# Layer 2 of an attention and FFN kernel: seven-product order, eight accumulator banks, squares kept on chip

### Which function is being tuned?

```python
scores = cap * tanh(q @ k.T / 8 / cap)            # 4 batches, 12 heads, 448 tokens, head size 64
attn = softmax(scores) @ v                        # -> x: 1792 tokens x 768
h = x @ w_in                                      # layer 1, 768 -> 2048
g = s * relu(h) ** 2 + b
out = g @ w_out                                   # layer 2, 2048 -> 768
```

### What was edited?

Each of the 14 steps takes the next three of all eight PSUM banks, instead of three banks fixed for each batch pair. The steps are taken in a new order, `ORDER`, in which batch pair 0 runs two to three products ahead of pair 1, so that the products with a bias (0 to 3) and those without are mixed. The weights of products 0 to 2 are split beside layer 1 of the last batch (before: those of product 0), the others during layer 2. The first 8 of the last batch's 16 squares stay on chip, where GpSimd reads them, and are neither stored nor loaded. The sums of `w_out` are all formed ahead of those of the squares, and in layer 2 a combining round has 9 inner steps (before: 8).

```diff
+ORDER = ((0, 0), (1, 0), (2, 0), (0, 1), (3, 0), (1, 1), (4, 0), (2, 1), (5, 0), (3, 1), (6, 0), (4, 1), (5, 1), (6, 1))
+STEPS = len(ORDER)
...
+BANKS = 8
+
+BIASED = 4
...
-COMBINED = ([(-1, k) for k in range(6)] + [(0, k) for k in range(HALF)] + [(-1, k) for k in range(6, HALF)]
-            + [(1, k) for k in range(HALF)])
+W_FIRST = 3
+
+COMBINED = [(pair, k) for pair in (-1, 0, 1) for k in range(HALF)]
...
+        def stays(n):
+
+            return (B - 1) * JT <= n < (B - 1) * JT + HALF
...
+        def b12_place(k):
+
+            return second_sum(1, k) if k < 2 else third_sum(0, k - 2) if k < 2 + ACCS else third_sum(1, k - 2 - ACCS)
+
         def hidden_tile(n):
-            return hidden_sb[:, n % 3, :]
+            return b12_place(n % JT) if stays(n) else hidden_sb[:, nth_out(n) % 3, :]
...
-        def acc(pair, d):
-            return (scores[:, d, :] if pair == 0 else scores[:, ACCS, :] if d == 0 else pv[:, d - 1, :])[:, 0:S]
+        def acc(step, d):
+            return banks[:, (step * ACCS + d) % BANKS, 0:S]
...
-                eng.wait_ge(out_used, HALVES * HALF * (i - W_BUFFERS + 1))
+                eng.wait_ge(out_used, HALF * (ORDER.index((i - W_BUFFERS, HALVES - 1)) + 1))
+
+        def biased(n):
+            return ORDER[n // HALF][0] < BIASED
...
+        def w_at(m):
+
+            i, t = divmod(m, W_STEPS)
+            return (RING + W_STEPS if i < W_BUFFERS else HALF * (ORDER.index((i - W_BUFFERS, HALVES - 1)) + 1) + RING
+                    ) + W_STEPS * t
+
+        def w_steps_at(n):
+            return [m for m in range(W_FIRST * W_STEPS, PRODUCTS * W_STEPS) if w_at(m) == n]
...
                         for j in (k, HALF + k):
-                            n = batch * JT + j
-                            sp.wait_ge(hidden_out[n % 3], 16 * (n // 3 + 1))
+                            if not stays(batch * JT + j):
+                                hidden_stored(batch * JT + j)
...
+                    elif pair == HALVES - 1 and half == 0:
+
+                        sp.dma_start(work_flat[:, 0:S], hidden[j, :, pair * 2 * S:(pair * 2 + 1) * S]
                                      ).then_inc(combine_in, 16)
...
             for j in range(JT):
-                store_hidden((B - 1) * JT + j)
-                if W_STEPS < j <= 2 * W_STEPS:
-                    load_w_out(W_RAW + j - W_STEPS - 1)
-
-                if j % 4 == 1:
-                    combine_store(combined + j // 4)
-                if j % 4 == 2:
-                    combine_load(combined + j // 4 + 1)
-            combined += JT // 4
-            for n in range(RAW, LAST):
-                load_g(n)
-
-                m, off = divmod(n - RAW - RING - 1, W_STEPS)
-                m += W_RAW + W_STEPS
-                if off == 0 and m < W_STEPS * PRODUCTS:
-                    load_w_out(m)
-                if n % HALF == 6 and combined < len(COMBINED):
+                if not stays((B - 1) * JT + j):
+                    store_hidden((B - 1) * JT + j)
+                else:
+                    sp.wait_ge(sq_done, (B - 1) * JT + j + 1)
+                if 2 <= j < W_FIRST * W_STEPS + W_RAW - 1:
+
+                    load_w_out(j + 1)
+                if j >= JT - RING:
+                    load_g(RAW + j - (JT - RING))
+
+                if j % 5 == 1:
                     combine_store(combined)
                     combined += 1
-                if n % HALF == 0 and n > HALF and combined < len(COMBINED):
+                if j % 5 == 2:
+                    combine_load(combined)
+            combine_store(combined)
+            combined += 1
+            for n in range(RAW + RING, LAST):
+                load_g(n)
+                for m in range(W_FIRST * W_STEPS + W_RAW, PRODUCTS * W_STEPS):
+                    if w_at(m - W_RAW) + RAW + 2 == n:
+                        load_w_out(m)
+                if n % 9 == 2 and n > 2 * HALF and combined < len(COMBINED):
+                    combine_store(combined)
+                    combined += 1
+                if n % 9 == 5 and combined < len(COMBINED):
                     combine_load(combined)
...
+            def free_acc(step, d):
+
+                last, d_of = divmod(step * ACCS + d - BANKS, ACCS)
+                if last < 0:
+                    if (step * ACCS + d) % BANKS in (G1, G1 + 1):
+                        pe.wait_ge(relu_done, B * JT)
+                    return
+                i, pair = ORDER[last]
+                nth = pair * ACCS + d_of + 1
+                if i == 0:
+                    pe.wait_ge(p1_copied, nth)
+                elif i == 1:
...
+                    pe.wait_ge(u3_done, nth)
+                else:
+                    pe.wait_ge(c21_done, nth)
...
+                    if i == 0:
+                        nc.scalar.copy(first_sum(pair, d), acc(step, d)).then_inc(p1_copied, 1)
+                    else:
+
+                        act.wait_ge(c11_stored[pair], 16 * ACCS)
+                        nc.scalar.copy(second_sum(pair, d), acc(step, d)).then_inc(p3_copied, 1)
...
             for j in range(JT):
                 rectify((B - 1) * JT + j)
-                if W_STEPS <= j < 2 * W_STEPS:
-                    w_out_high(j - W_STEPS)
-                if 2 * W_STEPS < j <= 2 * W_STEPS + RING:
-                    g_high(j - 2 * W_STEPS - 1)
+                if 1 <= j <= W_FIRST * W_STEPS:
+                    w_out_high(j - 1)
+                if j > JT - RING - 2 and j < JT - 1:
+                    g_high(j - (JT - RING - 1))
...
+                        if pair == 1:
+
+                            dve.wait_ge(combine_done, COMBINED.index((1, 1)) + 1)
+                        nc.vector.tensor_tensor(second_sum(pair, d), first_sum(pair, d), acc(step, d), ALU.add
...
-                        dve.wait_ge(c11_stored[pair], 16 * ACCS)
+                        dve.wait_ge(combine_done, COMBINED.index((1, HALF - 1 if pair else ACCS + 1)) + 1)
                         dve.wait_ge(u2_p3_done, nth)
-                        nc.vector.tensor_tensor(third_sum(pair, d), first_sum(pair, d), acc(pair, d), ALU.add
...
-            for m in range(W_STEPS):
-                w_out_low(m)
-            for n in range(RING):
-                g_low(n)
+            for j in range(JT):
+                if 1 <= j <= W_FIRST * W_STEPS:
+                    w_out_low(j - 1)
+                if j > JT - RING - 2 and j < JT - 1:
+                    g_low(j - (JT - RING - 1))
 
             for n in range(RING, LAST):
-                if w_step_at(n) is not None:
-                    w_out_low(w_step_at(n))
+                for m in w_steps_at(n):
+                    w_out_low(m)
...
+                    b12 = at[1]
+                    if pair == HALVES - 1:
+                        pool.wait_ge(sq_done, (B - 1) * JT + k + 1)
+                        b12 = b12_place(k)
+                    nc.gpsimd.tensor_tensor(at[0], b12, at[0], ALU.subtract).then_inc(combine_step, 1)
                     pool.wait_ge(combine_step, 3 * m + 1)
-                    nc.gpsimd.tensor_tensor(at[1], at[3], at[1], ALU.subtract).then_inc(combine_step, 1)
+                    nc.gpsimd.tensor_tensor(at[1], at[3], b12, ALU.subtract).then_inc(combine_step, 1)
```

More of the change, by code:

```diff
@@ L61 @@
 HALVES = B // 2
-STEPS = PRODUCTS * HALVES
+ORDER = ((0, 0), (1, 0), (2, 0), (0, 1), (3, 0), (1, 1), (4, 0), (2, 1), (5, 0), (3, 1), (6, 0), (4, 1), (5, 1), (6, 1))
+STEPS = len(ORDER)
+assert STEPS == PRODUCTS * HALVES
 LAST = STEPS * HALF
-BIASED = 4 * HALVES * HALF
+BANKS = 8
+BIASED = 4
 RING = CT
@@ L142, in attention_ffn @@
         y_places = [beside[:, CONSTS + u * S:CONSTS + (u + 1) * S] for u in range(2 * QK_SLOTS)]
-        y_places += [turned[:], xt[:], r_sum[:, 0, :], r_sum[:, 1, :], e_sum[:, 1, 0, :], e_sum[:, 1, 1, :]]
-        y_places += [hidden_sb[:, u, :] for u in range(3)] + [v_flat[:, u * S:(u + 1) * S] for u in range(2)]
+        y_places += [turned[:], xt[:], r_sum[:, 0, :]] + [hidden_sb[:, u, :] for u in range(3)]
+        y_places += [r_sum[:, 1, :], e_sum[:, 1, 0, :], e_sum[:, 1, 1, :]] + [v_flat[:, u * S:(u + 1) * S] for u in range(2)]
         y_places.append(e_flat[:, W_RAW * W_TILES * HALF_DM + RAW * S:][:, 0:S])
@@ L208, in attention_ffn @@
         y_done = sem("y_done")
-        p_copied = sem("p_copied")
+        p1_copied = sem("p1_copied")
+        p3_copied = sem("p3_copied")
         u2_done = sem("u2_done")
@@ L324, in free_w_place, with nth_biased @@
             else:
-                eng.wait_ge(out_used, HALVES * HALF * (i - W_BUFFERS + 1))
+                eng.wait_ge(out_used, HALF * (ORDER.index((i - W_BUFFERS, HALVES - 1)) + 1))
+        def biased(n):
+            return ORDER[n // HALF][0] < BIASED
+        def nth_biased(n):
+            return sum(biased(of) for of in range(n + 1))
         def acc_complete(eng, step, d):
@@ L385, in store_hidden, with hidden_stored @@
                 sp.wait_ge(sq_done, n + 1)
```

(123 more changed lines are left out.)

3 lines of the change are left out of this document (2 added, 1 removed).

### What does the profiler show before the change?

How to read it: one execution, slowest core, us unless ns; L and a number is a source line. 1 busy time by engine, 2 the same in 40 slices (tenths; PEclk the granted TensorE clock), 3 DMA queues, 4 the chain that set the end, 5 groups by cost and what they waited for, 6 DMA issues and landing times.

```text
span 598.6 us, 8830 instructions
## 1 busy us (share of the span) xinstructions
PE 587.4 (98%) x3074; PEld 467.9 (78%) x3074; DVE 428.2 (72%) x645; ACT 338.3 (57%) x406; POOL 180.1 (30%) x143
## 2 busy tenths in 40 slices
PE   8999999999999999999999999989999999999997
PEld 4335768677877868868769999979988998999996
DVE  5986999977686869778872033359999889766652
ACT  7985775775575575575652344455545554444430
POOL 0114976303433343434343332333333330000000
PEclk9999999999999999999999999999999999999999
DMA  8432454443545455565445967498898887766532
GB/s 295 154 111 71 120 166 158 133 149 138 191 175 212 163 193 211 208 211 213 165 150 192 350 219 230 178 332 310 306 335 299 279 307 263 225 223 196 173 106 89
DMA packets 63036, 122.71 MB, mean 205 GB/s; under 512 B 6609, under 2 KB 44561, under 8 KB 62993
## 3 DMA queue, kind: packets, MB, share of 16 engines
q1 hardware_dynamic: 62992, 122.16, 59.4%
HBM read 80.97 MB, written 41.16 MB: 204 GB/s over the span
## 4 chain that ended last, share of the span: by engine, by line
PE 61%; DMA 19%; POOL 10%; DVE 3%; ACT 3%; issue 2%; SPq 2%; DVEq 0%; ACTq 0%
PE banks L715 9%; PE banks L717 9%; PE banks L716 9%; DMA work<-hidden_scratch 8%; PE banks L660 8%; DMA t_scratch<-work 7%; PE banks L741 5%; PE banks L743 5%; PE banks L742 5%; PE banks L616 5%; POOL work L1253 2%; POOL work L1249 2%; POOL work L1251 2%; POOL work L1247 2%; DMA work<-w_out 2%
## 5 line engine op out<-in xcount | busy, mean ns | idle before, releaser
L715 PE MATMUL banks<-x_hi,w_hi 128*128 128x448 f32 x384 | 142.6, 371 | 0.0
L717 PE MATMUL banks<-x_hi,w_lo 128*128 128x448 f32 x384 | 140.4, 366 | 0.0
L716 PE MATMUL banks<-x_lo,w_hi 128*128 128x448 f32 x384 | 140.3, 365 | 0.0
L741 PE MATMUL banks<-x_hi,w_hi 128*128 128x448 f32 x336 | 123.7, 368 | 4.8 <-DVE x_lo L1102 4.8
L743 PE MATMUL banks<-x_hi,w_lo 128*128 128x448 f32 x336 | 123.2, 367 | 0.0
L742 PE MATMUL banks<-x_lo,w_hi 128*128 128x448 f32 x336 | 123.2, 367 | 0.0
L907 ACT ACTIVATE hidden_sb<-banks 128x448 f32<-128x448 f32 x64 | 34.8, 544 | 122.0 <-PE banks L717 114.7
L715 PEld LDWEIGHTS banks<-x_hi,w_hi 128*128 128x128 f32 x384 | 72.1, 188 | 20.3 <-issue 14.0
L925 ACT ACTIVATE x_hi<-e,beside 128x448 fp32r<-128x448 f32 x64 | 47.5, 759 | 56.9 <-DMA e<-hidden_scratch 32.6
L901 ACT ACTIVATE e<-e,beside 128x1792 f32<-128x1792 f32 (+1 forms) x48 | 76.2, 1607 | 1.2
L717 PEld LDWEIGHTS banks<-x_hi,w_lo 128*128 128x128 f32 x384 | 72.1, 188 | 6.0
(11 more groups left out here) (110 smaller groups left out, 787.9 us busy)
## 6 DMA issues: line engine op xcount, KB each, us to landing
hidden_scratch<-hidden_sb SPq DMA_DIRECT2D x64, 224.0 KB, 2.1
work<-hidden_scratch SPq DMA_DIRECT2D x32, 448.0 KB, 4.0
t_scratch<-work SPq DMA_DIRECT2D x32, 448.0 KB, 3.2
e<-t_scratch SPq DMA_DIRECT2D x64, 224.0 KB, 4.1
e<-hidden_scratch SPq DMA_DIRECT2D x48, 224.0 KB, 5.3
beside<-q_k SPq DMA_DIRECT2D x23, 448.0 KB, 4.8
work<-w_out SPq DMA_DIRECT2D x16, 384.0 KB, 3.8
s_scratch<-work SPq DMA_DIRECT2D x16, 384.0 KB, 2.9
```

What stands on the lines that cost most here:

```text
L715: nc.tensor.matmul(out, w_hi[:, j, w], x_hi[:, batch % 2, c, :], start=c == 0, stop=False)
L716: nc.tensor.matmul(out, w_hi[:, j, w], x_lo[:, batch % 2, c, :], start=False, stop=False)
L717: last = nc.tensor.matmul(out, w_lo[:, j, w], x_hi[:, batch % 2, c, :], start=False, stop=c == CT - 1)
L741: nc.tensor.matmul(out, w_tile(w_hi_flat, i, k, d), ring(x_hi, n), start=k == 0, stop=False)
```

### How long did it take before?

| What | Value |
|---|---|
| Median time | 599.15 us |
| Profiled execution: time, span | 600.41 us, 598.6 us |
| Busy share of the span: TensorE, VectorE, ScalarE, GpSimd | 98%, 72%, 57%, 30% |
| Granted TensorE clock, mean | 0.999 |
| Layer 2 on TensorE | from 382.9 us to 595.5 us |
| VectorE busy in 400 to 420 us, in 440 to 450 us, in 560 to 570 us | 18.40 of 20, 9.20 of 10, 6.30 of 10 |
| VectorE busy in 320 to 340 us (layer 1 of the last batch) | 0 of 20 |
| Loads that open four successive combining rounds of batch pair 1 start at | 418.94, 432.90, 449.36, 466.31 us |

### What happened to the run time?

Run time went down by 1.1%.

The kernel with the change takes a median of 592.94 us over six runs (592.76 to 594.03), the kernel before 599.07 us in the same set: ratio 0.9893, interval 0.9871 to 0.9914, so 1.1% less time. The profiled execution took 594.03 us (span 592.2 us), 6.4 us less than the profiled one of before.

The account below looks back on a forecast made before the run. TensorE was taken to bound layer 2, held up by VectorE. All or nearly all of the 4.8 us of waits and the restarts, plus some slower pace, would go: 599.15 - 6.3 = 592.8 us, range 590.8 to 596.5.

Parts of the forecast that it names:

- The ceiling of 8 us for layer 2, and 6.3 us of it taken: Layer 2, first to last matmul group: at most about 8 us to gain at 0.608 us a group; 6.3 us forecast.
- The three terms: Parts of layer 2's 8 us: 4.8 us of TensorE waits, about 1 of restarting after them, about 2 of slower pace.
- some of the slower pace: Layer 2: part of the about 2 us lost to groups slower than 0.608 us, after waits, would go.
- The waits come from VectorE: Layer 2: VectorE is full in products 0 to 3, so a late load or addition stops TensorE; four waits, 4.8 us.
- Weights moved and products mixed: Eight weight pieces, about 8 us of VectorE, move into layer 1; biased products mix with unbiased ones, needing one operation, not two.
- The eight banks take the wait on an accumulator's additions out of the step boundary: Layer 2 step boundaries: with eight banks, no wait there for an accumulator's additions; no size of its own given.
- The other side, ten microseconds of late loads: ScalarE's weight splitting in layer 1 and sync-queue combining rounds, both late, stop TensorE 10 us: about 603 us; chance of slower 0.05.

### Why was the prediction right?

**The cause.** Before the change VectorE had too much to do in the products with a bias: from 400 to 470 us it was busy for 64.8 of 70 us, so that what came late stayed late. That, with a late load ahead of the first wait and a late sum ahead of the last, cost layer 2 4.8 us of waits of TensorE and, through a slower pitch after such waits (groups of three matmuls at 0.62 instead of 0.608 us), about 2 us more. With the bias left out of these products, so that VectorE has one operation on an operand instead of two, and six operand loads issued earlier, the order, the banks, the place of the weights and the stores as before, the waits fell to 0.27 us; with the six loads alone 3.5 us of them stayed. The time fell less, to 595.87 us from 599.68, as 184 groups behind the wait that was left ran at the slower pitch. The change itself leaves 0.25 us. It does not take work from VectorE (425 us busy, before 428) but places it better: about 8 us of it moved into layer 1, and from 400 to 470 us VectorE is busy for 61.0 us.

**The ceiling of 8 us for layer 2, and 6.3 us of it taken:** right, with some luck in the last digit. Layer 2 gained 7.7 us in the two profiles (211.8 to 204.2 us), the medians differ by 6.1 us (599.07 to 592.94), and 592.8 us had been forecast. The three terms are all seen: of the 8.1 us that layer 2 took before above the short pitch, 4.8 are waits, 2.0 are pitch and the 1.4 that remain lie around the restarts, for which about 1 had been put down. The forecast let some of the slower pace go, and in the profiles all of it went; on the other hand layer 2 began 1.3 us later in the profile after, a start that scatters by 2 us between kernels. The two work against each other in the total. This table sets the profiles beside each other; a group is three matmuls on one operand, 336 of them make layer 2, and 335 at 0.608 us are 203.7 us. The medians come from three sets of runs, in which the kernel before took 599.07 us (first and last row), 598.4 us (the three rows with loads or weights moved and the old bias, and the change without the early loads) and 599.68 us (the row without bias and the one with all squares stored).

| Kernel | First to last group, us | Waits in layer 2, us | Groups in stretches at 0.62 us | Median, us |
|---|---|---|---|---|
| Before | 211.8 | 4.8 | 164 | 599.07 |
| Before, six operand loads early | 210.9 | 3.5 | 204 | 597.2 |
| Before, weights of three products beside layer 1 | 209.8 | 1.9 | 310 | 599.22 |
| Before, both of these | 206.7 | 1.3 | 34 | 596.5 |
| Before, loads early, no bias in products 0 to 3 | 206.4 | 0.3 | 184 | 595.87 |
| The change without the early loads | 204.7 | 0.7 | 0 | 593.69 |
| The change with all squares stored | 203.7 | 0.0 | 0 | 594.21 |
| The change | 204.2 | 0.3 | 0 | 592.94 |

Each 100 groups at 0.62 us cost 1.2 us. With the weights alone moved, three of the four waits went and the time did not, because all 310 groups behind the one that stayed ran at the longer pitch, 3.7 us. So the part "some of the slower pace" was right in kind, and a wait that stays can cost more through the pitch than by itself; that restarts set the pitch off is seen, why only some do is open.

**"The waits come from VectorE", all four:** not by VectorE alone. Ahead of the first, at 397.8 us, VectorE itself had been idle for 8 us, because the next operands were issued only at 389.9 us, behind a combining round in the sync queue. With six loads issued earlier that wait went, and the time moved by 0.2% (ratio 0.998, interval 0.996 to 1.0). The second and third, near 444 and 458 us, came while VectorE worked without a pause. Ahead of the fourth, at 502.3 us, it had waited 0.6 us for a sum formed by GpSimd and then worked for 15 us without a pause: here late sum and full engine go together, and with VectorE's second operation left out the wait went.

**Weights moved and products mixed:** that the mixing, or what came with it, is needed is shown: with the weights and the loads moved but the old order, 1.3 us of waits and 596.5 us remained (ratio 0.9969, interval 0.994 to 0.9998). That moving the weights is needed is not shown: alone it brought nothing (ratio 0.9997), and the new order without it was not run. How much of what remained is the order and how much the longer spacing of the combining rounds was not separated.

**"The eight banks take the wait on an accumulator's additions out of the step boundary":** no such wait is in the trace before; all four of its waits in layer 2 are for `x_lo`, VectorE's half of an operand. The banks make the new order possible, since three products in a row of one pair would otherwise share three banks; a gain of their own was not tried.

**The other side, ten microseconds of late loads:** ScalarE, splitting weights between the rectifications of layer 1, and the sync queue with its combining rounds could both have been late. It did not come, but its place was well named. With all squares stored TensorE waits 1.0 us in layer 1, behind ScalarE, which waits 8.4 us there for weights. With eight squares kept on chip ScalarE waits 5.8 us there for weights and TensorE not at all; in the time this is not seen (594.21 and 592.94 us in different sets, with ratios of 0.9908 and 0.9893 whose intervals overlap).

### What carries over to other kernels?

A wait is put down to the engine that came last, but ask what that engine did before: here one wait began with a load, two came from an engine that had not paused for 49 and 63 us, and one from a late sum that the same engine could not make good. When a feeding engine has no slack, every lateness reaches the engine that it feeds; look at its busy share in the stretch of the waits (64.8 of 70 us here), not in the whole (72%). Moving part of its work to a stage where it idles brought nothing alone here; whether the rest of the change needs it was not tried. Count the pitch as well as the gaps: a stream that restarts can run 2% slower long after a gap of a quarter of a microsecond, so that removing three waits out of four may bring nothing.

### What did the runs show of the hardware?

**Two pitches at one clock.** The granted clock is 1.00 (2.4 GHz) from 383 to 590 us in the kernel before, yet groups of three matmuls take 0.608 us in some stretches and 0.62 us in others. The longer pitch began only after a restart, once after a wait of 0.27 us, and mostly lasted until the next restart, or to the end. It can also end by itself: in the kernel before, these starts of groups behind the wait at 444.66 us come 0.62 and then 0.60 us apart, with no wait between them.

```profile
455.26 0.37 PE L741 MATMUL banks<-x_hi,w_hi 128*128 128x448 f32 x1
455.88 0.36 PE L741 MATMUL banks<-x_hi,w_hi 128*128 128x448 f32 x1
456.48 0.37 PE L741 MATMUL banks<-x_hi,w_hi 128*128 128x448 f32 x1
```

Other restarts kept 0.608, as the one after 0.25 us in the changed kernel and the one after 1.0 us with the weights and the loads moved in the old order. What decides it stays open. The Trainium skill, "TensorE: Matmul & The Clock Gate", section "Back-to-back issue gap", says that the spacing in a stream of weight loads and matmuls is set by both operations together. Here a weight load takes 188 ns and the spacing is 203 or 207 ns; no run changes one of the two operations alone, so this rule is not tested here.

**VectorE beside GpSimd.** This is the timeline of both engines in the kernel before, around one combining round.

```profile
437.61 0.51 DVE L1097 TENSOR_SCALAR e_sum<-e,beside 128x448 f32<-128x448 f32 x1
438.25 0.63 DVE L1102 TENSOR_TENSOR x_lo<-e_sum,x_hi 128x448 fp32r<-128x448 f32 x1
438.51 1.37 POOL L1247 TENSOR_TENSOR work<-work 128x448 f32<-128x448 f32 x1 [9.89 <-DMA work<-hidden_scratch]
438.80 1.35 DVE L1097 TENSOR_SCALAR e_sum<-e,beside 128x448 f32<-128x448 f32 x1
439.97 1.20 POOL L1249 TENSOR_TENSOR work<-work 128x448 f32<-128x448 f32 x1
440.28 1.37 DVE L1102 TENSOR_TENSOR x_lo<-e_sum,x_hi 128x448 fp32r<-128x448 f32 x1
...
444.32 0.50 DVE L1097 TENSOR_SCALAR e_sum<-e,beside 128x448 f32<-128x448 f32 x1
```

While GpSimd works, VectorE's two operations on an operand take about 1.35 us each instead of 0.51 and 0.63; the four operations of a round cost VectorE some 3 us. So the means of 0.68 and 0.76 us mix two kinds of stretch, and the wait at 444.66 us follows such a round. Added up over the timeline from 383 to 510 us, what VectorE's operand and weight operations take above their short times is, as an estimate, 19 of its 107.4 us. GpSimd's rounds are thus part of what fills VectorE; no run takes them away, so their share in the waits is not shown. The Trainium skill, "SBUF — State Buffer", section "SBUF: two separate sides", says that the two engines share a pair of ports as an exclusive lock: the operation that starts first has it for its whole length, and the other waits. For VectorE it names operations with two inputs in SBUF and those in a mode that uses both ports. The alternating starts of these rows agree, and L1102 has two such inputs. L1097 has one, and is slowed as much; which mode it ran in, no run here shows.
